# The mixing output one step later in the attention loop, with three stacked copies instead of four

**Profiler page.** One profiled execution on the slowest core, in us unless ns is written; L12 is line 12 of the kernel. 1 busy time (PEld: TensorE's weight loads), 2 busy tenths in 40 slices (PEclk: granted clock), 3 DMA queues, 4 the chain that ended last, 5 costly groups with the idle time before them and its releaser, 6 DMA issues.

```text
span 764.7 us, 12097 instructions
## 1 busy us (share of the span) xinstructions
PE 740.4 (97%) x4941; PEld 647.8 (85%) x4941; DVE 308.8 (40%) x554; ACT 232.5 (30%) x531; POOL 172.3 (23%) x222
## 2 busy tenths in 40 slices
PE   6889998999999999999999999999999999999998
PEld 3777776788888888888888888898888888888887
DVE  6678888321122111221122112211257483929281
ACT  3455556420121101210121102111145463727271
POOL 6766667579100000000000000433200000000000
PEclk8799999999999999999999999999999999999999
DMA  8444454234100000000000000111000101010101
GB/s 310 128 158 151 167 181 128 71 95 136 47 0 1 1 1 0 1 1 1 0 1 1 1 0 11 60 55 42 1 1 0 51 1 50 0 50 2 50 1 50
DMA packets 16230, 38.28 MB, mean 50 GB/s; under 512 B 1968, under 2 KB 4528, under 8 KB 16176
## 3 DMA queue, kind: packets, MB, share of 16 engines
q1 hardware_dynamic: 16176, 37.51, 15.3%
HBM read 32.78 MB, written 4.72 MB: 49 GB/s over the span
## 4 chain that ended last, share of the span: by engine, by line
PE 96%; DVE 2%; ACT 2%; issue 0%
PE ps L436 26%; PE ps L438 26%; PE ps L437 26%; PE ps L533 3%; PE ps L500 3%; PE ps L482 2%; PE ps L520 1%; PE ps L510 1%; PE ps L540 1%; PE ps L452 1%; ACT plt L710 1%; PE ps L465 1%; PE ps L472 1%; PE ps L577 1%; PE ps L446 1%
## 5 line engine op out<-in xcount | busy, mean ns | idle before, releaser
L916 DVE SCALAR_TENSOR_TENSOR h_lo<-ps,h_hi 128x462 fp32r<-128x462 f32 (+1 forms) x80 | 51.1, 639 | 317.6 <-ACT h_hi L746 317.6
L746 ACT ACTIVATE h_hi<-ps 128x462 fp32r<-128x462 f32 (+1 forms) x80 | 44.5, 556 | 342.5 <-PE ps L438 342.5
L436 PE MATMUL ps<-h_hi,wb 128*128 128x462 f32 (+1 forms) x320 | 119.2, 373 | 0.9 <-DVE xt L903 0.9
L436 PE MATMUL ps<-x_hi,wa_a 128*128 128x462 f32 (+1 forms) x320 | 119.5, 373 | 0.1
L437 PE MATMUL ps<-x_lo,wa_a 128*128 128x462 f32 (+1 forms) x320 | 119.3, 373 | 0.0
L438 PE MATMUL ps<-h_hi,wb 128*128 128x462 f32 (+1 forms) x320 | 119.3, 373 | 0.0
L438 PE MATMUL ps<-x_hi,wa_a 128*128 128x462 f32 (+1 forms) x320 | 119.2, 372 | 0.0
L437 PE MATMUL ps<-h_lo,wb 128*128 128x462 f32 (+1 forms) x320 | 118.5, 370 | 0.0
L386 POOL CAST wa_a<-stage 128x512 fp32r<-128x512 f32 x16 | 9.7, 608 | 297.6 <-PE ps L438 297.6
L436 PEld LDWEIGHTS ps<-h_hi,wb 128*128 128x128 f32 x320 | 60.3, 188 | 7.7 <-POOL wb L388 1.1
L436 PEld LDWEIGHTS ps<-x_hi,wa_a 128*128 128x128 f32 x320 | 60.4, 189 | 7.6 <-DVE x_lo L909 0.5
(11 more groups left out here) (95 smaller groups left out, 1076.4 us busy)
## 6 DMA issues: line engine op xcount, KB each, us to landing
stage<-w_slots SPq DMA_DIRECT2D x48, 256.0 KB, 2.7
qk<-qk_t SPq DMA_DIRECT2D x16, 586.0 KB, 5.7
vw<-v_win SPq DMA_DIRECT2D x16, 320.0 KB, 3.0
vg<-v_grp SPq DMA_DIRECT2D x16, 288.0 KB
out_t<-ostage SPq DMA_DIRECT2D x12, 231.0 KB, 2.0
out_t<-ostage SPq DMA_DIRECT2D x4, 230.5 KB, 2.2
out_t<-ostage SPq DMA_DIRECT2D x4, 230.0 KB, 2.0
um<-u_mix SPq DMA_DIRECT2D x1, 320.0 KB, 11.5
```

What stands on the lines that cost most here:

```text
L436: t.matmul(dst, w_lo, a_hi, start=start, stop=False)
L746: a.activation(h_hi[:, m % 4, 0:TILES[tile]], h_ps(m, TILES[tile]), ACT.Relu).then_inc(hhi_ready, 1)
L916: v.scalar_tensor_tensor(h_lo[:, m % 4, 0:w], h_ps(m, w), 0.0, h_hi[:, m % 4, 0:w].bitcast(F32), ALU.max, ALU.subtract).then_inc(hlo_ready, 1)
```

**Starting point.**

- time before, median of 3: 770.31 us (769.96 to 770.53)
- profiled execution, its time: 766.45 us
- its span: 764.7 us
- TensorE (PE) busy: 740.4 us, 97% of the span
- VectorE (DVE) busy: 308.8 us, 40%
- ScalarE (ACT) busy: 232.5 us, 30%
- GpSimd (POOL) busy: 172.3 us, 23%
- 40 to 60 us: PE, DVE, ACT, POOL busy: 18.54, 16.71, 11.28, 12.02 of 20 us

**Task.**

```python
def reference(...):
    x = attention(q, k, v)                 # 4 batches x 576 tokens x 512 (8 heads x 64)
    h = x.transpose(0, 2, 1) @ U @ V       # U 576x32, V 32x576: mixing over tokens
    u = x + h.transpose(0, 2, 1)
    x = u + np.maximum(u @ w_ch1, 0.0) @ w_ch2
    h = np.maximum(x @ w_in, 0.0)
    return (h * sigmoid(conv3(h))) @ w_out
```

**Patch.** The projection `mix_down` moves from before the transposes of a step to behind them; `mix_up` and `add_mix` run one pair later (n-5 instead of n-4); the result of the projection lies in bank 0 beside the local scores instead of bank 7, with other waits. On ScalarE `round_z` and `copy_second` move, on VectorE the mixing operations and the second `add_mix`, now behind `pool_qk`. Two halves of pair 13 are multiplied after the loop. U and V are stacked three times; the product of the two low parts is gone.

```diff
@@ -60,7 +60,7 @@
 TAPS = 3
 STAGES = 4
 SPLIT_AT = (3, 4, 6, 8, 10, 12, 13, 14)
-COPIES = 4
+COPIES = 3
 W_ORDER = ([("w1", m) for m in range(8)] + [("w2", m) for m in range(4)]
            + [w for m in range(8, MC) for w in (("w1", m), ("w2", m - 4))] + [("w2", m) for m in range(MC - 4, MC)]
            + [("in", j) for j in range(JC)] + [("out", j) for j in range(JC)])
@@ -225,10 +225,10 @@
             return pl[:, n % RING, :].rearrange("p (i h k) -> p i h k", i=NI, h=2)
 
         def z_ps(n):
-            return ps[:, 7 if n < NP - 2 else 6, 384:512]
+            return ps[0:COPIES * RANK, 0 if n < NP - 4 else 7 if n < NP - 2 else 6, 384:512]
 
         def u_ps(n, s):
-            bank = {(NP - 2, 0): 7, (NP - 1, 0): 5, (NP - 1, 1): 7}.get((n, s), 4)
+            bank = {(NP - 3, 0): 7, (NP - 2, 0): 7, (NP - 1, 0): 5, (NP - 1, 1): 7}.get((n, s), 4)
             return ps[:, bank, 0:TN]
 
         def h_ps(m, n):
@@ -375,10 +375,10 @@
                 pool.wait_ge(vm_loaded, 16)
                 g.tensor_copy(vm4[:], vm[:]).then_inc(vm_hi_made, 1)
                 pool.wait_ge(vm_hi_made, 1)
-                for low in (slice(RANK, 2 * RANK), slice(3 * RANK, 4 * RANK)):
-                    g.tensor_tensor(vm4[low, :], vm[low, :], vm4[low, :].bitcast(F32),
-                                    ALU.subtract).then_inc(vm_made, 1)
-                pool.wait_ge(vm_made, 2)
+                low = slice(RANK, 2 * RANK)
+                g.tensor_tensor(vm4[low, :], vm[low, :], vm4[low, :].bitcast(F32),
+                                ALU.subtract).then_inc(vm_made, 1)
+                pool.wait_ge(vm_made, 1)
 
             def split_weights(n):
                 slot = w_slot(W_ORDER[n])
@@ -442,6 +442,8 @@
                 pe.wait_ge(qk_loaded[r], 16 * (n // RING + 1))
                 if n >= 1:
                     pe.wait_ge(lsub_ready, n)
+                if n >= 5:
+                    pe.wait_ge(zlo_ready, n - 4)
                 for h in range(2):
                     t.matmul(sl[:, h, :, :], idb[:], mask[:], start=True, stop=False, skip_group_check=True)
                 for i in range(NI):
@@ -525,7 +527,10 @@
                 pe.wait_ge(xq_ready, n + 1)
                 if n == 0:
                     pe.wait_ge(um_loaded, 16)
-                pe.wait_ge(pair_stored, min(n + 2, NP))
+                if n < NP - 4:
+                    pe.wait_ge(lsub_ready, n + 5)
+                else:
+                    pe.wait_ge(pair_stored, min(n + 2, NP))
                 if n == NP - 1:
                     pe.wait_ge(zlo_ready, n)
                 for blk in range(TB):
@@ -536,7 +541,7 @@
 
             def mix_up(n, s):
                 pe.wait_ge(zlo_ready, n + 1)
-                pe.wait_ge(vm_made, 2)
+                pe.wait_ge(vm_made, 1)
                 t.matmul(u_ps(n, s), z4[:, n % 2, :], vm4[:, s * TN:(s + 1) * TN], start=True,
                          stop=True).then_inc(u_ready, 1)
 
@@ -582,40 +587,46 @@
             def output_step(n):
 
                 if n >= 2:
+                    mix_down(n - 2)
+                if n >= 3:
                     pe.wait_ge(plt_ready, n + 1)
-                    mix_up(n - 2, 0)
+                    mix_up(n - 3, 0)
                 second_transposes(n)
+                if n >= NP - 2:
+                    pe.wait_ge(zlo_ready, n - 1)
                 local_output(n)
-                if n >= 2:
-                    pe.wait_ge(u_stored, 2 * (n - 2) + 1)
-                    mix_up(n - 2, 1)
+                if n >= 3:
+                    pe.wait_ge(u_stored, 2 * (n - 3) + 1)
+                    mix_up(n - 3, 1)
                 pooled_output(n)
 
             for n in range(NP):
                 local_scores(n)
                 pooled_scores(n)
-                if n >= 4:
-                    mix_down(n - 4)
                 if n >= 2:
                     transposes(n - 2)
-                if n >= 2:
                     output_step(n - 2)
-                if n >= 4:
-                    pe.wait_ge(u_stored, 2 * (n - 4) + 2)
+                if n >= 5:
+                    pe.wait_ge(u_stored, 2 * (n - 5) + 2)
                 if n >= 3:
                     tokens(n - 3)
 
 
             pe.wait_ge(lsub_ready, NP)
+            pe.wait_ge(zlo_ready, NP - 4)
             hidden(0, 0)
             for n in (NP - 2, NP - 1):
-                mix_down(n - 2)
                 transposes(n)
                 output_step(n)
-                pe.wait_ge(u_stored, 2 * (n - 2) + 2)
+                pe.wait_ge(u_stored, 2 * (n - 3) + 2)
                 tokens(n - 1)
                 hidden(0, n - NP + 3)
+            pe.wait_ge(pair_stored, NP)
+            mix_up(NP - 3, 0)
+            pe.wait_ge(xq_ready, NP - 1)
+            mix_up(NP - 3, 1)
             mix_down(NP - 2)
+            pe.wait_ge(u_stored, 2 * NP - 4)
             tokens(NP - 1)
             hidden(0, 3)
             mix_up(NP - 2, 0)
@@ -746,14 +757,14 @@
                 a.activation(h_hi[:, m % 4, 0:TILES[tile]], h_ps(m, TILES[tile]), ACT.Relu).then_inc(hhi_ready, 1)
 
             for n in range(NP):
+                if n >= 2:
+                    copy_transposed(n - 2)
+                local_exponentials(n)
+                pooled_exponentials(n, 0)
                 if n >= 4:
                     round_z(n - 4)
                 if n >= 2:
-                    copy_transposed(n - 2)
-                local_exponentials(n)
-                if n >= 2:
                     copy_second(n - 2)
-                pooled_exponentials(n, 0)
                 pooled_exponentials(n, 1)
                 if n >= 2:
                     copy_pooled_output(n - 2)
@@ -764,8 +775,8 @@
                     round_x(0, (n - NP + KC,))
             for n in (NP - 2, NP - 1):
                 relu(0, n - NP + 2)
+                copy_transposed(n)
                 round_z(n - 2)
-                copy_transposed(n)
                 copy_second(n)
                 copy_pooled_output(n)
                 copy_tokens(n - 1)
@@ -892,7 +903,7 @@
 
             def residual_z(n):
                 dve.wait_ge(zhi_ready, n + 1)
-                low = slice(2 * RANK, 4 * RANK)
+                low = slice(2 * RANK, 3 * RANK)
                 v.tensor_tensor(z4[low, n % 2, :], z_ps(n)[low, :], z4[low, n % 2, :].bitcast(F32),
                                 ALU.subtract).then_inc(zlo_ready, 1)
 
@@ -927,14 +938,15 @@
             for n in range(NP):
                 local_maxima(n)
                 pooled_maxima(n)
+                local_reciprocals(n)
+                if n >= 5:
+                    add_mix(n - 5, 0)
                 if n >= 4:
                     residual_z(n - 4)
-                    add_mix(n - 4, 0)
-                local_reciprocals(n)
-                if n >= 4:
-                    add_mix(n - 4, 1)
                 if n + 1 < NP:
                     pool_qk(n + 1)
+                if n >= 5:
+                    add_mix(n - 5, 1)
                 pooled_reciprocals(n)
                 if n >= 2:
                     store_pair(n - 2)
@@ -944,13 +956,15 @@
             for n in (NP - 2, NP - 1):
                 residual_h(0, n - NP + 2)
                 residual_z(n - 2)
-                add_mix(n - 2, 0)
-                add_mix(n - 2, 1)
+                add_mix(n - 3, 0)
+                add_mix(n - 3, 1)
                 store_pair(n)
             residual_h(0, 2)
+            add_mix(NP - 3, 0)
+            add_mix(NP - 3, 1)
             residual_z(NP - 2)
+            residual_h(0, 3)
             add_mix(NP - 2, 0)
-            residual_h(0, 3)
             residual_z(NP - 1)
             add_mix(NP - 2, 1)
             add_mix(NP - 1, 0)
```

**Predicted.** The loop through the second mixing addition behind pooling was to keep steps at 8.5 to 8.6 us; the edges, less possible late-step costs, gave about 1.8 us gain: 768.5 us, range 766.2 to 770.8.

**Outcome.** Run time stayed within half a per cent, up by 0.38%.

The changed kernel takes 768.84 us (median of 20), the kernel before 766.59 us in its 20 executions beside it; the ratio, which leaves out the changed kernel's two slow executions (779.31 and 780.54 us), is 1.0038, 95% interval 1.002 to 1.0055: slower, where faster was forecast. Of the changed kernel's 20, 11 had a mean TensorE clock of 0.989 and 9 a lower one (0.969 to 0.982) and some 4.7 us more. The 20 of before fall into two such groups by their times (11 and 9); in the executions of the kernel before that ran beside the experiments, times as in the first group came with a clock of 0.988 to 0.989 and times as in the second with 0.984. At the higher clock the medians are 765.58 us before and 768.45 us changed, 2.87 us apart. The first three executions before, 770.31 us in the median, all have times of the lower clock.

What follows compares the result with a forecast made beforehand.

Steps and rivals of the forecast that it cites:

- What bounds the step: Attention loop: TensorE's own work would fit in about 7.8 us, but token transposes wait for the second addition behind pooling.
- The sum of that loop: Attention step, copy to next copy: 8.86 us less some 0.3 overlap between neighbours, so 8.5 to 8.6, as now.
- The last three loop steps: Last loop steps, with the split of x on VectorE: projection's wait for the subtraction may cost 0.1 us each.
- The edges: First projection step about 1 us shorter; two steps behind the loop save 0.7 each; some 0.3 returns before last tokens.
- The wait for the subtraction as the danger of the steady steps: Subtraction 0.2 us late in eleven steps, projection and all behind slip: 772 us; slower by over 0.2% had chance 0.13.
- The copies: Three stacked copies in the mixing projection: shorten a weight load at most, off the path that sets the step.
- The base: Time of the kernel before, from which the forecast gain of about 1.8 us was taken to reach 768.5 us.

Runs made afterwards that it cites:

- longer projection: Changed kernel with two more projection matmuls, result overwritten, ahead of the projection in seven steps (pairs 1 to 7); 770.21 us, ratio 1.0038 to the kernel before.

**Why the prediction was wrong.**

- **What bounds the step: right.** The forecast was that filling TensorE's gap behind the transposes with the mixing projection would not shorten the attention steps, because the second mixing addition, now behind the pooling of q and k, would hold the token transposes. It does: TensorE waits 0.8 us there in every steady step. With the addition put ahead of the pooling again the step falls from 8.80 to 8.17 us and the kernel from 768.84 to 765.34 us; with that swap alone in the kernel before, its step grows from 8.50 to 9.38 us.
- **The sum of that loop: wrong, and this turned the sign.** The durations and waits round the loop that ends in the second addition were added to 8.86 us, and "some 0.3 of overlap between neighbours" taken off, so the step came out at 8.5 to 8.6, about what it was. The single durations hold within 0.06 us. The overlap did not: in the kernel before, addition and pooling overlap by 0.09 us, and four such pairs would make about the 0.3, but in the new order the residual (VectorE's low part of the projection's result) stands between the two. There the first addition starts 0.09 us early, and residual, pooling and second addition each start 0.03 us after the end of their neighbour: together nothing. The step was 8.80 us, 0.30 more than before, in eight steps 2.42 us.
- **The main cause of the slower kernel** is this residual: it works on partitions 64 to 95, its neighbours from partition 0, and in the new order it stands in the middle of the work that sets the step. With the low part moved to partitions 0 to 31, and nothing else, the step falls to 8.43 us and the kernel to 764.63 us, 4 us less: at the higher clock it is 1.1 us quicker than the kernel before, where the changed kernel is 2.9 us slower. The step is then a little below what the sum had said.
- The Trainium skill has this as a model, on the page "VectorE: DVE Perf Modes", section "Two Vector instructions with no wait between them": an instruction is held until all earlier ones have finished when its input begins in another group of 32 partitions than the last input from the same memory, or its output in another than the last output into it. All three gaps of 0.03 us agree with it, and so does the overlap of 0.07 to 0.09 us between those of their neighbours that do not need each other's result; the price (0.35 us for the three) is from the traces. In the kernel before, VectorE was idle for 1.05 us right behind the same residual, waiting for TensorE, so a late start there cost nothing that mattered.
- **The last three loop steps: size wrong, and the path only in part right.** The forecast was 0.1 us each, because VectorE's split of x delays the subtraction (the scores less their maxima) for which the projection waits; it was 0.32 each (27.35 instead of 26.40 us). TensorE did wait 1.33 to 1.38 us for it, but in two of the three steps the chain that ended last passes the projection by: the split holds up VectorE's own row of maxima, subtraction, row sums, residual, pooling and second addition. With the split moved behind the maxima the three take 25.52 us; with the low part at partition 0 instead, and the split where it was, 26.23 us, so without the residual's late start nothing of the loss against the kernel before is left.
- **The edges: right in sum.** The first step with a projection, which has no output to add yet, became 1.13 us shorter (about 1 expected), the two steps behind the loop 1.87 (1.4), and 0.82 us (0.3) came back before the last tokens: 2.18 us together, where 2.1 were expected.
- **The wait for the subtraction as the danger of the steady steps: wrong.** The forecast saw the strongest way to a slower kernel in the projection waiting 0.2 us for the subtraction of its own step and delaying all behind it. The wait is there, 0.33 us a step, but with slack behind it: 0.44 us more work behind that wait in seven steps left the step at 8.80 us.
- **The copies: right.** Three stacked copies were expected to act off this path. With four again in the changed kernel the step stays at 8.80 us.
- **The base: luck.** The forecast of 768.5 us is near the measured 768.84 us only because it started from 770.31 us, three executions with times of the lower clock; against the 766.59 us of twenty, 1.8 us less would have been 764.8.

Open: at equal clock the medians are 2.87 us apart, and the change accounts for 1.26 us in the two traces. The profiled execution before was 0.87 us above the median of its group, and 0.74 us lie ahead of the first tokens, where the two have nearly the same work. Four traces of kernels with the changed loop (longer projection, four copies, split moved, low part moved) show two waits each of 0.3 to 0.9 us of the pooling for the load of q and k in the steady steps, which neither kernel's own trace has; whether such waits make up the rest was not measured. Why the clock falls in some executions and not in others stays open.

**What to carry to other kernels.**

When work is moved into a gap, write down the whole loop that the next wait closes, with the starts of its operations and not their durations, and take an overlap only from the same two neighbours in the same order. On VectorE, let small operations on a slice of partitions begin at the same partition as their neighbours: here one number, 64 or 0, decided whether the change lost 2.9 us or gained 1.1 (at the higher clock). A wait that vanishes in one place tells nothing until the place is found where the loop closes next.

**What was not expected of the hardware.**

- An operation on 32 partitions can slow the larger ones around it: with it at partition 64 it, the pooling behind it and the addition behind that lost their early start of 0.07 to 0.09 us, and the three together 0.35 us of 2.13.
- TensorE's clock: with the second addition alone put back, one of the last loop steps made TensorE wait 1.88 us, behind steps with waits of 0.58 us; right behind it the granted clock fell to 0.50 (1.2 GHz of 2.4) for some 10 us, and the step took 12.47 us. All ten executions had a mean clock of 0.982 to 0.984. With the split of x moved as well, so that no wait there is above 0.58 us, the clock stayed at 1.00 in the trace and four of four executions were at 0.989: 759.54 instead of 765.34 us. But such a wait is neither enough nor the only occasion: a second one of 1.85 us, at 133 us in the trace with the second addition alone put back, and waits of 1.33 to 1.38 us in the trace of the changed kernel left the clock at 1.00, with four copies it fell to about 0.5 behind a wait of 1.36 us, and three of ten executions had a low clock also where the split alone was moved.
- The projection with 96 columns of weights instead of 128 took 1.47 instead of 1.54 us for ten records at the same place of the step (three and four copies in the changed kernel; 1.57 in the kernel before), and the residual on 32 partitions 0.29 us like that on 64.
